# A float32r mask product, a power-of-two fill, and another order of early weight loads in an attention plus two-layer-MLP kernel

**Trace summary.** One profiled execution on the slowest core, in us unless ns is written; L12 is line 12 of the kernel. 1 busy time (PEld: TensorE's weight loads), 2 busy tenths in 40 slices (PEclk: granted clock), 3 DMA queues, 4 the chain that ended last, 5 costly groups with the idle time before them and its releaser, 6 DMA issues.

```text
span 655.4 us, 10913 instructions
## 1 busy us (share of the span) xinstructions
PE 642.4 (98%) x4545; PEld 592.5 (90%) x4545; DVE 181.5 (28%) x332; ACT 223.0 (34%) x456; POOL 270.2 (41%) x218
## 2 busy tenths in 40 slices
PE   8989999999999999999999999999999999999997
PEld 6768999999999999989989899899888899899896
DVE  6756311111111111322231322321332321322311
ACT  4557644232214443532114332123332123332110
POOL 4797686000006377661009761009661018661000
PEclk9979999999999999999999999999999999999999
DMA  8784334100000012021001320002320003200111
GB/s 277 190 228 122 125 102 143 50 1 1 0 1 1 0 45 86 19 71 41 1 0 65 103 69 23 0 1 68 125 65 1 0 2 97 96 1 0 49 49 48
DMA packets 11240, 38.76 MB, mean 59 GB/s; under 512 B 1536, under 2 KB 1536, under 8 KB 11200
## 3 DMA queue, kind: packets, MB, share of 16 engines
q1 hardware_dynamic: 11200, 38.19, 18.7%
HBM read 35.83 MB, written 2.36 MB: 58 GB/s over the span
## 4 chain that ended last, share of the span: by engine, by line
PE 91%; POOL 3%; issue 2%; DVE 2%; DMA 1%; ACT 1%; SPq 0%; POOLq 0%; DVEq 0%; ACTq 0%
PE ps L999 56%; PE ps L1012 15%; PE ps L1058 15%; DVE o_acc L863 1%; PE ps L984 1%; DMA w_raw<-w 1%; PE ps L991 1%; POOL v L378 1%; PE ps L909 1%; PE ps L912 1%; PE ps L950 1%; ACT w_hi L505 0%; POOL w_lo L411 0%; DVE g_lo L846 0%; PE ps L957 0%
## 5 line engine op out<-in xcount | busy, mean ns | idle before, releaser
L411 POOL TENSOR_TENSOR w_lo<-w_raw,w_hi 128x1024 fp32r<-128x1024 f32 (+2 forms) x60 | 116.8, 1955 | 149.3 <-ACT w_hi L505 149.1
L999 PE MATMUL ps<-w_hi,g_hi 128*128 128x512 f32 x288 | 113.4, 394 | 0.0
L999 PE MATMUL ps<-w_hi,g_lo 128*128 128x512 f32 x288 | 113.3, 393 | 0.0
L999 PE MATMUL ps<-w_lo,g_hi 128*128 128x512 f32 x288 | 113.2, 393 | 0.0
L643 ACT ACTIVATE g_hi<-ps 128x384 fp32r<-128x384 f32 x80 | 38.2, 489 | 138.2 <-PE ps L999 123.8
L846 DVE SCALAR_TENSOR_TENSOR g_lo<-ps,g_hi 128x384 fp32r<-128x384 f32 x80 | 43.4, 555 | 111.1 <-ACT g_hi L643 111.1
L816 DVE TENSOR_TENSOR g_lo<-ps,g_hi 128x384 fp32r<-128x384 f32 x48 | 26.7, 557 | 165.3 <-ACT ps L620 165.3
L411 POOL TENSOR_TENSOR w_lo<-xr,w_hi 128x1024 fp32r<-128x1024 f32 (+1 forms) x17 | 40.4, 2374 | 72.7 <-ACT w_hi L505 72.7
L505 ACT ACTIVATE xr<-ps 128x384 f32<-128x384 f32 x56 | 27.5, 491 | 116.0 <-PE ps L999 108.3
L999 PE MATMUL ps<-x_hi,w_hi 128*128 128x384 f32 x192 | 65.1, 339 | 1.3 <-DVE g_lo L846 1.3
L999 PEld LDWEIGHTS ps<-w_hi,g_lo 128*128 128x128 f32 x288 | 54.1, 188 | 12.7
(11 more groups left out here) (110 smaller groups left out, 1041.2 us busy)
## 6 DMA issues: line engine op xcount, KB each, us to landing
w_raw<-w SPq DMA_DIRECT2D x48, 512.0 KB, 3.4
qk_raw<-qk SPq DMA_DIRECT2D x8, 579.0 KB, 6.5
v_win<-vw SPq DMA_DIRECT2D x16, 216.0 KB, 4.7
v_raw<-vr SPq DMA_DIRECT2D x8, 288.0 KB
out<-o_acc SPq DMA_DIRECT2D x9, 256.0 KB, 2.0
pr<-probs SPq DMA_DIRECT2D x1, 18.0 KB, 3.3
```

The costliest lines, as they stand in the source:

```text
L411: return pool.tensor_tensor(dst, raw, hi.bitcast(F32), ALU.subtract)
L999: ins = pe.matmul(dst, w, x, start=(start and n == 0), stop=(stop and n == len(pairs) - 1), skip_group_check=True)
```

**Timings so far.**

- time, median of three: 655.13 us
- the profiled execution, its own time: 657.15 us
- its span: 655.4 us
- PE busy: 642.4 us (98%)
- POOL, ACT, DVE busy: 270.2, 223.0, 181.5 us
- granted TensorE clock, mean: 0.995
- chain that ended last: PE 91%, POOL 3%, issue 2%, DVE 2%

**Computes.**

```python
# q, k, v: (2, 8, 576, 64) float32
q_d, k_d, v_d = (x.reshape(B, H, S // 4, 4, D).mean(axis=3) for x in (q, k, v))
out_up = np.repeat(sm_attn(q_d, k_d, v_d), 4, axis=2)        # softmax attention on 144 positions
mask = np.abs(pos[:, None] - pos[None, :]) < 4
scores = np.where(mask, scale * q @ k.T, -1e9)
out_local = softmax(scores) @ v                               # a band of 7 keys for each query
x = (out_up + out_local) -> (1152, 512)
h = x @ w_in; x = (h * sigmoid(h)) @ w_out                    # d_ff = 2048
p = domain_probs / (domain_probs.sum(-1) + 1e-9)
out = sum over 4 experts e of p[:, e] * (relu(x @ w1[e]) @ w2[e])   # d_ff = 1024
```

**Modification.** The mask's identity and the mask itself become float32r tiles (`ident_r`, `mask`), so that the two mask products of each head pair run in float32r; the fill is -2^33 instead of -8e9. The extra transpose that `scores_down` did ahead of its products goes. The second, third and fourth early weight units are loaded, copied and subtracted at other steps of the attention loop (`LOAD_AT`, `HIGH_AT`, `LOW_IN` in place of `EARLY`), and the fourth after it. The load of the fifth q/k pair waits for the first `values`. ACT does the local exponential before it evacuates the transposes. GpSimd does all remaining low halves of the first layer before `x_low` of the last four head pairs. In the experts, DVE adds the last block of the expert before (`weigh`) one place later.

```diff
@@ -55,7 +55,7 @@
     SCALE = float(D) ** -0.5
     SCALE_D = SCALE / (R * R)
     EPS = 1e-9
-    NEG = -1e9 / SCALE
+    NEG = -2.0 ** 33
     assert PAIRS == KT and B == 2 and N == 8 and 2 * D == P and FT2 == HALF and E == 4
 
     out_v = out.rearrange("(t p) d -> t p d", p=P)
@@ -83,16 +83,13 @@
         att.close()
         g_hi = sb("g_hi", [P, RING, NB], F32R)
         g_lo = sb("g_lo", [P, RING, NB], F32R)
-        pr = sb("pr", [P, T // P, E])
-        pr_sum = sb("pr_sum", [P, T // P])
-        pr_rec = sb("pr_rec", [P, T // P])
-        tick = sb("tick", [P, 4])
 
         att = ExitStack()
         asb("early_lows", [P, FIRST, UNIT])
         ident = asb("ident", [P, P])
         band = asb("band", [GQ, W])
-        mask = asb("mask", [P, GT, W])
+        mask = sb("mask", [P, GT, W], F32R, att)
+        ident_r = sb("ident_r", [P, P], F32R, att)
         v_win = asb("v_win", [HS + ROWS, 2, G, D])
         v_raw = asb("v_raw", [HQ, 2, 4, R, D])
         q2 = asb("q2", [P, S // 2])
@@ -122,6 +119,10 @@
         combos = asb("combos", [P, 4, 2, NB])
         att.close()
         o_acc = sb("o_acc", [P, T // P, DM])
+        pr = sb("pr", [P, T // P, E])
+        pr_sum = sb("pr_sum", [P, T // P])
+        pr_rec = sb("pr_rec", [P, T // P])
+        tick = sb("tick", [P, 4])
 
         ps = ctx.enter_context(nc.psum_tensor("ps", [P, 8, 512], F32))
         TB, SLB, SDB, OUTB = 0, 2, 4, 6
@@ -202,7 +203,9 @@
             if 0 <= n < N:
                 do(n)
 
-        EARLY = {1: 0, 2: 1, 4: 2, N: 3}
+        LOAD_AT = {0: 0, 5: 2, 7: 3}
+        HIGH_AT = {1: 0, 3: 1, N: 2}
+        LOW_IN = {2: 0, 3: 1, N + 1: 2}
         XHALF = N // 2
 
         def x_of(x, n):
@@ -290,6 +293,8 @@
                 if n >= 2:
                     sp.wait_ge(s_full, n - 1)
                     sp.wait_ge(qkd_ready, 2 * n - 2)
+                if n == XHALF:
+                    sp.wait_ge(pv_done, 1)
                 sp.dma_start(qk_raw[:, n % 2, :], qk[n]).then_inc(qk_in[n % 2], 16)
 
             def load_v(n):
@@ -315,12 +320,12 @@
 
             def step(s):
                 stage(s + 1, load_qk)
+                if s == 3:
+                    early_unit(1)
                 stage(s - 1, load_win)
                 stage(s, load_v)
-                if s in (0, 1):
-                    early_unit(s)
-                if s in (4, 6):
-                    early_unit(s // 2)
+                if s in LOAD_AT:
+                    early_unit(LOAD_AT[s])
                 if s == 3:
                     sp.dma_start(pr[:, :, :].rearrange("p t e -> p (t e)"), probs).then_inc(pr_in, 16)
 
@@ -360,12 +365,12 @@
             pool.wait_ge(band_set, 1)
             pool.affine_select(out=band[:, :], in_=band[:, :], compare_op=ALU.is_ge, fill=NEG, base=2 * PAD,
                                pattern=[[-1, W]], channel_multiplier=1).then_inc(band_set, 1)
-            pool.wait_ge(mask_set, QP)
-            pool.memset(mask[0:GQ, 0, 0:PAD], NEG).then_inc(mask_set, 1)
+            pool.wait_ge(mask_set, QP + 1)
+            pool.memset(mask[0:GQ, 0, 0:PAD].bitcast(F32), NEG).then_inc(mask_set, 1)
             last = GQ * ((G - 1) % QP)
-            pool.wait_ge(mask_set, QP + 1)
-            pool.memset(mask[last:last + GQ, (G - 1) // QP, W - PAD:W], NEG).then_inc(mask_set, 1)
             pool.wait_ge(mask_set, QP + 2)
+            pool.memset(mask[last:last + GQ, (G - 1) // QP, W - PAD:W].bitcast(F32), NEG).then_inc(mask_set, 1)
+            pool.wait_ge(mask_set, QP + 3)
             pool.memset(tick[:, 0:1], 0.0).then_inc(tick_set, 1)
             pool.memset(tick[:, 1:2], 0.0).then_inc(g_ready, CREDIT)
             pool.memset(tick[:, 2:3], 0.0).then_inc(acc_free, CREDIT)
@@ -410,12 +415,13 @@
             def low(dst, raw, hi):
                 return pool.tensor_tensor(dst, raw, hi.bitcast(F32), ALU.subtract)
 
+            def flat(x, u):
+                return x[:, u, :] if isinstance(u, int) else x[:, bass.ds(u, 1), :].rearrange("p o n -> p (o n)")
+
             def low_unit(u, s):
 
-                at = bass.ds(u, 1)
                 pool.wait_ge(whi_done, u + 1)
-                low(w_lo[:, at, :].rearrange("p o n -> p (o n)"), w_raw[:, s, :],
-                    w_hi[:, at, :].rearrange("p o n -> p (o n)")).then_inc(w_ready, 1)
+                low(flat(w_lo, u), w_raw[:, s, :], flat(w_hi, u)).then_inc(w_ready, 1)
 
             def low_quarters(u):
                 pool.wait_ge(whi_done, u + 1)
@@ -431,8 +437,8 @@
                 stage(s - 1, down_v)
                 if s - 4 in range(XHALF - 1):
                     x_low(s - 4)
-                if s - 1 in EARLY:
-                    low_quarters(EARLY[s - 1])
+                if s in LOW_IN:
+                    low_quarters(LOW_IN[s])
 
             down_qk(0)
             for s in range(N + 2):
@@ -443,12 +449,12 @@
                     for s in range(RAW):
                         low_unit(i * RAW + s, s)
 
+            low_unit(FIRST - 1, (FIRST - 1) % RAW)
             pool.wait_ge(pv_done, N)
             pool.wait_ge(xf_done, N + 1)
-            low_units(FIRST, HALF)
+            low_units(FIRST, FT1)
             for n in range(XHALF, N):
                 x_low(n)
-            low_units(HALF, FT1)
 
             def combo(dst, plus, minus, after, done):
                 if after:
@@ -597,8 +603,8 @@
                 if s == N:
                     act.wait_ge(tick_set, 1)
                     act.activation(tick[:, 3:4], tick[:, 0:1], ACT.Silu)
+                stage(s, exp_local)
                 stage(s - 1, evac_p0)
-                stage(s, exp_local)
                 stage(s, exp_down)
                 if s == N:
                     hidden1(0, 0)
@@ -607,8 +613,8 @@
                 stage(s - 2, evac_up)
                 if s - 3 in range(XHALF):
                     x_high(s - 3)
-                if s in EARLY:
-                    split_hi(EARLY[s])
+                if s in HIGH_AT:
+                    split_hi(HIGH_AT[s])
 
             def hidden1(t, f):
                 act.wait_ge(h_full, t + 1)
@@ -684,7 +690,7 @@
                 copy(*window_mask(c)).then_inc(mask_set, 1)
             for s in range(N + 2):
                 step(s)
-            AHEAD = len(EARLY)
+            AHEAD = len(HIGH_AT)
             for f in range(FT1):
                 if f >= 2:
                     hidden1(f, f)
@@ -816,6 +822,8 @@
                 dve.tensor_tensor(g_lo[:, f % GB, :], ps[:, h_bank(t, f), 0:NB], g_hi[:, f % GB, :].bitcast(F32),
                                   ALU.subtract).then_inc(g_ready, 1)
 
+            dve.wait_ge(ident_set, 1)
+            dve.tensor_copy(ident_r[:, :], ident[:, :]).then_inc(mask_set, 1)
             dve.wait_ge(band_set, 2)
             for c in range(2, QP):
                 dve.tensor_copy(*window_mask(c)).then_inc(mask_set, 1)
@@ -878,10 +886,10 @@
                 low_relu(first + C11, h1, first + C11 + 1)
                 if q == 0:
                     end1()
-                elif p == 0:
-                    weigh(e - 1, BLOCKS - 1)
                 low_relu(first + C21, h0, first + C21 + 1)
                 low_relu(first + C22, kept(SUM_C22), first + C22 + 1)
+                if q and p == 0:
+                    weigh(e - 1, BLOCKS - 1)
 
             def last_tiles(e):
                 for f in range(FT2):
@@ -945,9 +953,9 @@
                 if not (isinstance(n, int) and n == 0):
                     pe.wait_ge(pl_ready, n)
                 else:
-                    pe.wait_ge(mask_set, QP + 2)
+                    pe.wait_ge(mask_set, QP + 3)
                 for h in range(2):
-                    pe.matmul(ps[:, SLB + h, 0:LC], ident[:, :], mask[:, :, :].rearrange("p t j -> p (t j)"),
+                    pe.matmul(ps[:, SLB + h, 0:LC], ident_r[:, :], mask[:, :, :].rearrange("p t j -> p (t j)"),
                               start=True, stop=False, skip_group_check=True)
                 for g in range(G):
                     t, c = g // QP, g % QP
@@ -964,7 +972,6 @@
                 pe.wait_ge(qkd_ready, n * 2 + 2)
                 if not (isinstance(n, int) and n == 0):
                     pe.wait_ge(pd_ready, n)
-                pe.transpose(ps[:, SDB + 1, 3 * SD - P:3 * SD], ident[:, :], ident[:, :])
                 for half in range(2):
                     for h in range(2):
                         rows = slice(D * h, D * h + D)
```

**Forecast.** The attention stage was taken as bound by loads and single waits, then TensorE; behind it TensorE runs without pause. Gains of 3 + 2.5 + 2.5 + 1 = 9 us, less 0.5 for new waits, gave 646.5 us, range 641 to 653.

**After the run.** The kernel now needs 0.59% less time.

The changed kernel takes 650.48 us, the median of eight executions (649.48 to 653.92), against 653.52 us before (eight, 651.82 to 657.44). The ratio is 0.9941 with a 95% interval of 0.9918 to 0.9964: faster by 0.6%, about 3 us. The profiled execution is the slowest of the eight, and that of the kernel before is as slow among its own: 3.6 us above its median, as this one is 3.4 us above.

A forecast was written before the change was run, and what follows sets the result against it.

The forecast's parts named there:

- The change leaves its products there as they are; the time can only come out of the attention stage.: Behind about 68 us, TensorE runs one product behind another; no gain was expected there, all of it in the attention stage.
- The later `weigh` gives nearly nothing.: In the experts, the weighted sum placed later was given no term in the sum.
- The stall for the weight load: Middle of the attention loop: ACT waits 3.1 us for a weight load, holding evacuations; moving the copy gives 3 us.
- The clock, 2.5 us to be won back: After that stall the clock is 0.83 over 20 us, losing about 3.4 us; without it 2.5 us should stay.
- The mask product: Attention head pairs: float32r and the dropped transpose save 1.0 us each, counting in some three of eight: 2.5 us.
- The one weight load less ahead of the third q/k pair: Attention stage loads: one weight load less ahead of that pair may give 1 us more.
- The forecast's strongest way to the other side: Attention loop: TensorE idles more, falls to the lower clock throughout, about 662 us; slower by over 1% had chance 0.06.

The follow-up runs named there:

- two kernels with the same attention code: The changed kernel, 650.48 us, and the changed kernel with the weighted sum (`weigh`) back at its old place, 652.57 us.
- the two of its variants with tiles moved: Kernel before with an unused 64-byte tile ahead of the attention tiles, 658.13 us; kernel before with four small tiles behind `o_acc`, 653.11 us.

**Why the prediction was right in its range and too large in its size.**

The forecast was 646.5 us with a range of 641 to 653, from a gain of 8.6 us. The time is 650.5 us, inside the range, and the gain 3.0 us, a third of the forecast. The forecast gain was to come from the attention stage, and the measured one came from behind it, so that the time fell inside the range is luck.

The main cause of the measured outcome is outside the part that was forecast. The attention stage ends at 67.97 us before and 67.96 us after, and the 3.3 us of difference between the two traces lie behind it; by the medians the stage is 64.3 us before and 64.6 us after, an estimate, and the interval of the ratio leaves it up to 1 us of loss or 2 us of gain. Of the 3.3 us, 2.7 us come from where four small tiles were put. Moved behind `o_acc`, as the change does, they let the low weights start 320 bytes lower, and with that move alone the first layer's twelve products took 2.08 us instead of 2.10 us, and the time behind the attention stage was 584.8 us instead of 587.4 us. The whole kernel with that move alone took 653.1 us against 653.7 us, which is within the noise, as its attention stage came out 2 us longer for a reason that stays open. The other 0.6 us come from the later weighted sum: put back alone, it made the time behind the stage 584.7 us instead of 584.1 us.

Point by point:

- "The change leaves its products there as they are; the time can only come out of the attention stage." This step failed. The products are the same, their operands' addresses are not. The diff shows it, in four tile lines that look like housekeeping.
- "The later `weigh` gives nearly nothing." Small, as said, but 0.6 us is a fifth of the result. The 1.3 us of waits for low halves in the experts were in the table of waits.
- The stall for the weight load, 3 us. The wait is gone as said: ACT's 3.1 us are not there any more, and TensorE is 5.5 us ahead at the seventh head pair. The 3 us do not show in the time: with all of the change but the float32r mask product TensorE was 4.5 us ahead there, and the stage was 64.9 us against 64.3 by the medians of five and 21 executions, though the interval leaves room for up to 3 us of gain. The step that failed is that a lead in the middle of the stage would last to its end; in the changed kernel TensorE then waited 1.59 us for a q/k load and 1.06 us for GpSimd's sums. That it was these waits, and not the clock behind them, that took it all is not shown.
- The clock, 2.5 us to be won back. This step failed by its sign. It took one stall for the cause of all low clock, so that without the stall the clock would stay. After the change the mean granted clock was 0.9881 over eight executions, against 0.9966 over 65 of the kernel before. At a span of 650 us the 0.0085 between them is 5.5 us of full-speed time, an estimate. What low clock and the waits around it cost together, the kernel before tells: its executions at 0.999 or more took 652.65 us in the median, those at 0.995 or less 655.84 us, 3.2 us more.
- The mask product, 2.5 us, for 1.0 us in three head pairs (which makes 3.0). It was priced at 0.18 us for two and took 0.38 us from the first's start to the next group, against 0.84 us before: 0.46 us saved per head pair where 0.7 was said, 0.7 with the transpose where 1.0 was said. And no gain from it shows in the time. With the new orders, the float32 mask product took 650.8 us against 650.5 us. On the kernel before, the float32r product alone made it slower, 656.4 against 653.5 us (ratio 1.0037, 1.0011 to 1.0063), all of it in the attention stage. Its ten executions had clocks of 0.979 to 0.990.
- The one weight load less ahead of the third q/k pair, 1 us. No run tests it alone; the stage as a whole gained nothing that shows.
- The forecast's strongest way to the other side, that TensorE idles more and falls to the lower clock, is what happened, in part and not for the whole stage: two stretches of some 7 and 13 us in the changed kernel's trace, one of 7 us in that of the kernel before.

How a shorter product can cost the clock: in the attention stage TensorE works on what loads, GpSimd's sums and its own instructions deliver, and what it saves it then waits. That is argued from the traces, each of one execution. Every one with the float32r mask showed waits of 1 to 2.7 us, and a lower granted clock in stretches after some of them. The kernel before shows the same on a smaller scale: one fall, to 0.66 over 40 to 50 us, behind a wait of 2.26 us. A wait does not always cost the clock, as a pause of 1.39 us in that kernel left it at 1.00. One such wait was tested. With 25 more filler products ahead of the loop, the 1.1 us pause in TensorE's instructions at 18 us was gone (0.16 us was the longest such pause left), and the clock from 20 to 30 us rose from 0.67 to 1.00. It did not help the time (651.3 us): TensorE waited 4.6 us for GpSimd's sums and q/k loads, and the clock was at 0.56 from 50 to 60 us all the same. The Trainium skill, page "TensorE: Matmul & The Clock Gate", section "HAM oscillation — how this bites in real kernels", says that products which alternate with waits for loads are throttled anew after each wait; the waits it tells of are longer than these. The changed kernel's trace agrees in one place, 0.50 from 50 to 60 us after the 1.59 us wait for a q/k load; but a wait of 1.06 us for GpSimd's sums in it, which ends at 41.91 us, has no fall behind it: the clock is 1.00 from 42 to 46 us.

What stays open: by which rule the place of the low weights sets the time of their products, and whether it is they alone: they are the only operand of TensorE that moved, but tiles that the other engines use moved with them. Open too is why the stage's median was 2 us longer with only the tiles moved. The float32r mask product brings a tile of 512 bytes that moves the attention tiles behind it, and its 2.9 us loss on the kernel before was not measured apart from that move. That the 1.5 us between two kernels with the same attention code is chance was argued from the spread, not shown.

**What to carry to other kernels.**

Cut both traces at one point that both share before reading anything into a total: here the stage that was changed ended at the same time, and the gain was behind it. A lead in the middle of a stage is no gain until the stage ends earlier. In a stage paced by loads, as this one, work taken off TensorE can turn into waits, and if they cost its clock the kernel can get slower (656.4 against 653.5 us here); look first at what it waits for. In a kernel that is 98% products, a tile moved in memory is a change of its own, and is measured alone.

**What the runs showed of the hardware that was not expected.**

- The time from start to start of float32r products of 384 columns depended on where tiles lie, the low weights being the only operand of TensorE among those that moved: 2.10 us for twelve with their start at 142784 bytes of the partition, 2.08 us at 142464, 2.10 to 2.11 us at 142848. Behind the attention stage that made 587.4, 584.8 and 590.0 us. The same placement gave the same time to 0.1 us in each of five kernels. The Trainium skill, page "TensorE: Matmul & The Clock Gate", section "Wait — 56ns, not 53.3ns?", gives N / 2.4 GHz + 2.5 ns from start to start, which would be 162.5 ns for 384 columns, an estimate; the rows give 2.08 / 12 = 173 ns and 2.10 / 12 = 175 ns. The measurement decides: it is 7 to 8% above the rule, which has no term for an address.
- In the first turn of the loop TensorE paused 1.1 to 2.7 us at one fixed count of its own instructions, in all five executions traced with the float32r mask where it came there at 18 to 19 us. Where it came there at 20.4 us, it did not pause. Three kernels with a float32 mask (the one before, and the two of its variants with tiles moved) paused 1.2 to 1.4 us at a later count, at 24 us, with the clock at 1.00 from 20 to 30 us. That TensorE's own instructions came late there is argued from the lack of any other releaser, and not shown.
- The time of one and the same kernel went with its granted clock: 652.65 us in the median at a mean clock of 0.999 or more (31 executions of the kernel before), 655.84 us at 0.995 or less (26).
- Two mask products of 190 columns took 0.84 us in float32 and 0.38 us in float32r at full clock, from the first's start to the next group: 2.2 times. The trace has four records of them in float32 and two in float32r.
